# Rounding value's last block one unit later, splitting the second block sum one unit later, and storing the last tokens from one queue

## The chip, the core and the metric

The kernel runs on one NeuronCore of a Trainium2 chip. The metric is the device time of one execution in microseconds (us), lower is better. The engines are PE (matrix multiply), DVE (vector), ACT (scalar), POOL (GpSimd) and SP (which here only issues DMA transfers). PE writes to eight PSUM banks, `bank0` to `bank7`. ACT and SP issue DMAs, each on a queue of its own.

## What is computed

Three layers on 3072 tokens of width 384 (4 batches of 768 tokens, 8 heads of 48):

```
for t in range(S):                                   # delta-rule attention
    y[:, :, t] = einsum('bhd,bhde->bhe', q[:, :, t], state)
    v_old = einsum('bhde,bhd->bhe', state, k_n[:, :, t])
    state = state + bt * einsum('bhd,bhe->bhde', k_n[:, :, t], v[:, :, t] - v_old)
for e in range(4):                                   # mixture of 4 experts, all of them used
    out += p[:, e:e+1] * (maximum(x @ w1[e], 0) @ w2[e])
gate = 1 / (1 + exp(-(x @ w_gate)))                  # gated layer, hidden width 1536
return (gate * (x @ w_val)) @ w_out
```

## The kernel before

**Number format.** Every large matmul operand is kept as two fp32r numbers, a high part (rounded by an ACT copy) and a low part (the rest, a subtraction on DVE or POOL). A product is three matmuls: low by high, high by low, high by high (lines 1864, 1865, 1866, in the helper `three`).

**Attention** works in 12 windows of 256 tokens (two batches times 128 tokens, `NW` = 12). At the end of window w ACT rounds the window's result to `yhi` (two halves, o = 0 and 1) and DVE makes `ylo` (line 717). `store_y` (lines 392 to 401) stores both as `x_hi` and `x_lo` in HBM, and `load_x` (403) loads them back with rows as features, for the first half of expert 0, which PE computes one window later ("up", line 1020, then "down", line 1031). For the last window SP stores and loads only the high parts. The low parts are stored from ACT's queue (lines 622 to 629) and loaded from ACT's queue (line 654 on), into the memory of `ylo`. Behind the loads of the high parts SP issues two large loads, `x_first` (line 467, 768 KB each, in memory called `room`), the tokens of the first chunk of the next layer.

**The experts and the gated layer** work in units. A unit computes a 2 by 2 block product by the Strassen-Winograd scheme: 11 matmul triples into the banks BA to BE, whose operands A (weights) and B (tokens) are blocks or sums of blocks (S1 to S4, T1 to T4). ACT copies one bank into another where a sum is shared ("seeding": BA into BB gives `b_seeded`, BA into BC `c_seeded`, BC into BD `d_seeded`) and copies BE into `p5`, which DVE adds into BA and BD. Units 0 to 35 are expert units. From unit 36 (`NG`) they alternate: a gate unit (kind 0), whose four result blocks ACT turns into `gates` by a sigmoid, then a value unit (kind 1), whose four blocks DVE multiplies with the gates (`product`, line 1792, into `prod`, one buffer), ACT rounds to the high part in `hpool` (`out`, line 1640) and DVE subtracts for the low part (`low`, line 1785). Gate and value unit form a group of 256 hidden columns, 18 groups in all. Eight pieces of the previous group's product with `w_out` (six matmuls of 384 columns each) are spread over the next two units, pieces 0 to 3 in the gate unit, 4 to 7 in the value unit. A piece waits (line 1904) for the low parts of the previous group: 3 of the 4 for pieces 0 to 3, all 4 for pieces 4 to 7.

Beside that, each unit prepares weights for three units later: POOL makes the sums S1 to S4 (`add_gated`, lines 1511 to 1516), ACT rounds direct blocks and sums (`renew_gated`, after the second block), POOL subtracts (`low_gated`, line 1523).

**The turns.** The tokens of the gated layer are transposed out of `acc` in the units of `TURN`, six per 1024 tokens: units 29 to 34, then 35, 36, 38, 40, 42, 44, then 46 to 56 by twos. The third turn of each set yields two block sums, T3 and T2. POOL splits each in `split_total` (lines 1538, 1540) into one pair of buffers, `total_parts` (parts of `stage` and `room`), and SP stores them (`store_made`, line 1379, stores at 1390). The second split must wait until the stores of the first have read the buffers: `past(pool, total_out, 32 * (m - 1))`.

The order of the work on each engine is the order of the code; each engine goes through its own loop over the units and waits on semaphores.

## Time and profile before

| | us |
|---|---|
| median of 3 runs | 1618.57 (1617.37 to 1619.64) |
| the profiled execution | 1621.73 |
| its span, first to last instruction | 1619.9 |

| engine | busy us | share |
|---|---|---|
| PE | 1561.1 | 96% |
| DVE | 951.4 | 59% |
| ACT | 637.4 | 39% |
| POOL | 574.1 | 35% |

The mean granted clock of PE is 0.983 of full speed (2.4 GHz). Attention takes the first 478 us or so, the experts the time to about 1150 us, the gated layer the rest. PE's busy share says little by itself, as matmuls overlap and their ends are modelled; what counts is where PE waits, for what, and how far apart the starts of its matmuls are.

### The profile page before, as it was taken

What the parts mean: (1) busy time and instruction counts of PE and PEld (TensorE: products, weight loads), DVE (VectorE), ACT (ScalarE), POOL (GpSimd) and SP (SyncE); (2) the same over time, 40 slices, a digit from 0 to 9 for tenths busy, and PEclk for the clock granted to TensorE, in tenths of its full rate; (3) what the DMA queues carried; (4) which work ended last, traced back from release to release, by engine and by line L of the source; (5) the groups of instructions that cost most, each with busy time, mean ns of one, the idle gap of its engine ahead of it and who ended that gap; (6) DMA issues with size and microseconds to landing.
All of it is one profiled execution on the core that took longest, in us unless ns stands there. A gap on an engine that the chain in (4) does not pass through costs nothing.

```text
span 1619.9 us, 38148 instructions
## 1 busy us (share of the span) xinstructions
PE 1561.1 (96%) x15622; PEld 1387.5 (86%) x15622; DVE 951.4 (59%) x1685; ACT 637.4 (39%) x1233; POOL 574.1 (35%) x790
## 2 busy tenths in 40 slices
PE   6899999999989999999999999999999998999999
PEld 5788888888878989999999999999878887888888
DVE  5777888788633445555555555555555564555545
ACT  3343444444312333233332343233445544455452
POOL 4654544445305610003200131002455554544540
PEclk8899999999999999999999999999999999999999
DMA  6335443453348555033231141342432163323111
GB/s 144 69 84 143 115 102 94 113 119 80 86 152 299 185 169 175 8 110 95 101 118 53 66 137 51 96 141 90 156 118 89 52 191 118 98 86 133 55 34 39
DMA packets 212684, 176.69 MB, mean 109 GB/s; under 512 B 87040, under 2 KB 168320, under 8 KB 212512
## 3 DMA queue, kind: packets, MB, share of 16 engines
q1 hardware_dynamic: 210848, 173.47, 35.7%
q8 instruction: 125, 2.05, 0.5%
q10 hardware_dynamic: 1664, 0.79, 0.2%
q14 instruction: 47, 0.39, 0.1%
HBM read 134.90 MB, written 39.32 MB: 108 GB/s over the span
## 4 chain that ended last, share of the span: by engine, by line
PE 63%; DVE 3%; ACT 2%; POOL 1%; DMA 1%; issue 1%; SPq 0%; DVEq 0%; ACTq 0%; POOLq 0%
PE bank L1864 21%; PE bank L1866 21%; PE bank L1865 21%; DVE tb L1792 1%; DVE hpool L1785 1%; ACT hpool L1557 1%; DMA yc_lo<-room 1%; ACT bank L1557 1%; PE bank L1931 0%; POOL room L1540 0%; DMA xpool<-x_lo 0%; ACT wch L1557 0%; POOL wcl L1523 0%; POOL w2sl L1530 0%; POOL stage L1538 0%
## 5 line engine op out<-in xcount | busy, mean ns | idle before, releaser
L1864 PE MATMUL bank<-w2sl,hpool 128*128 128x384 f32 x864 | 290.9, 337 | 7.2 <-DVE hpool L1785 7.2
L1865 PE MATMUL bank<-w2sh,hpool 128*128 128x384 f32 x864 | 292.6, 339 | 0.0
L1866 PE MATMUL bank<-w2sh,hpool 128*128 128x384 f32 x864 | 292.0, 338 | 0.0
L1704 DVE SCALAR_TENSOR_TENSOR acc<-bank,pn,acc 128x384 f32<-128x384 f32 x312 | 188.8, 611 | 91.3 <-PE bank L1866 91.3
L1557 ACT ACTIVATE bank<-bank 128x512 f32<-128x512 f32 x216 | 125.7, 582 | 222.9 <-PE bank L1866 222.9
L1781 DVE SCALAR_TENSOR_TENSOR hpool<-bank,hpool 128x512 fp32r<-128x512 f32 x144 | 99.4, 692 | 145.0 <-ACT hpool L1638 145.0
L1864 PEld LDWEIGHTS bank<-w2sl,hpool 128*128 128x128 f32 x864 | 162.8, 188 | 25.4 <-DVE hpool L1785 8.4
L1865 PEld LDWEIGHTS bank<-w2sh,hpool 128*128 128x128 f32 x864 | 162.7, 188 | 18.0
L1638 ACT ACTIVATE hpool<-bank 128x512 fp32r<-128x512 f32 x144 | 86.0, 599 | 226.8 <-PE bank L1866 226.3
L1864 PE MATMUL bank<-xpool,wch 128*128 128x512 f32 x408 | 161.6, 396 | 5.4 <-ACT bank L1557 4.2
L1866 PEld LDWEIGHTS bank<-w2sh,hpool 128*128 128x128 f32 x864 | 162.7, 188 | 0.0
L1866 PE MATMUL bank<-xpool,wch 128*128 128x512 f32 x408 | 162.4, 398 | 0.0
L1865 PE MATMUL bank<-xpool,wcl 128*128 128x512 f32 x408 | 161.8, 397 | 0.0
L1776 DVE TENSOR_TENSOR bank<-bank,tb 128x512 f32<-128x512 f32 x144 | 100.7, 700 | 93.4 <-ACT bank L1557 93.3
L1523 POOL TENSOR_TENSOR wcl<-w1raw,wch 128x384 fp32r<-128x384 f32 x72 | 62.4, 887 | 223.2 <-ACT wch L1557 223.2
L1742 DVE TENSOR_TENSOR acc<-bank,acc 128x384 f32<-128x384 f32 x120 | 66.5, 555 | 84.0 <-PE bank L1866 84.0
L1470 POOL TENSOR_TENSOR wcl<-w1raw,wch 128x384 fp32r<-128x384 f32 (+1 forms) x24 | 21.1, 904 | 231.5 <-ACT wch L1557 231.5
L575 ACT ACTIVATE XY<-bank 128x256 f16<-128x256 f32 (+1 forms) x120 | 55.2, 472 | 116.9 <-DVE Yt L678 114.5
L1557 ACT ACTIVATE hpool<-tb 128x512 fp32r<-128x512 f32 x84 | 53.0, 631 | 103.0 <-DVE tb L1792 103.0
L1864 PEld LDWEIGHTS bank<-xpool,wch 128*128 128x128 f32 x408 | 77.0, 189 | 18.7 <-ACT bank L1557 7.6
L1866 PEld LDWEIGHTS bank<-xpool,wch 128*128 128x128 f32 x408 | 76.9, 188 | 16.6
L1865 PEld LDWEIGHTS bank<-xpool,wcl 128*128 128x128 f32 x408 | 77.0, 189 | 9.4
(204 smaller groups left out, 3380.3 us busy)
## 6 DMA issues: line engine op xcount, KB each, us to landing
w1raw<-in_moe_w_gate SPq DMA_DIRECT2D x18, 384.0 KB, 3.3
w1raw<-in_moe_w_val SPq DMA_DIRECT2D x18, 384.0 KB, 3.3
w1raw<-in_moe_w_out SPq DMA_DIRECT2D x18, 384.0 KB, 4.1
yc_hi<-stage SPq DMA_DIRECT2D x27, 256.0 KB, 4.0
brep<-in_beta SPq DMA_DIRECT2D x24, 256.0 KB, 5.7
xpool<-x_hi SPq DMA_DIRECT2D x22, 256.0 KB, 3.4
xpool<-x_lo SPq DMA_DIRECT2D x22, 256.0 KB, 4.1
k_raw<-in_k SPq DMA_DIRECT2D x12, 384.0 KB, 4.7
```

Source lines behind the costliest of these rows:

```text
L575: return nc.scalar.activation(dst, src, ACT.Copy, scale=scale)
L1470: last = nc.gpsimd.tensor_tensor(wc[1][:, j, at, :], raw, wc[0][:, j, at, :].bitcast(F32), ALU.subtract)
L1523: last = nc.gpsimd.tensor_tensor(wc[1][:, j, at, :], src, wc[0][:, j, at, :].bitcast(F32), ALU.subtract)
L1557: return nc.scalar.activation(dst, src, ACT.Copy)
L1638: nc.scalar.activation(h[:, n, 0, :], src[:, :], ACT.Relu).then_inc(qh_done, 1)
L1704: return nc.vector.scalar_tensor_tensor(out=rows, in0=src[:, 0:D], scalar=pn[:, tile, e:e + 1], in1=rows, op0=ALU.mult, op1=ALU.add)
L1742: nc.vector.tensor_tensor(rows, src[:, 0:D], rows, ALU.add).then_inc(q_done, 1)
L1776: nc.vector.tensor_tensor(t[:, :], t[:, :], p5, ALU.add).then_inc(done, 1)
L1781: nc.vector.scalar_tensor_tensor(out=h[:, n, 1, :], in0=src[:, :], scalar=0.0, in1=h[:, n, 0, :].bitcast(F32), op0=ALU.max, op1=ALU.subtra ...
L1864: mm(dst, stat[0], mov[1], start=first, stop=False, skip_group_check=True)
L1865: mm(dst, stat[1], mov[0], start=False, stop=False, skip_group_check=True)
L1866: return mm(dst, stat[0], mov[0], start=False, stop=last, skip_group_check=True)
```

## The change

Three parts. **Last tokens:** SP stores high and low parts of the last window too, each half after both are ready; ACT's four stores are gone, its four loads stay; and the two `x_first` loads wait until all loads of the last window's tokens have landed. **Second block sum:** the split and the stores of T2 are taken out of the third turn's unit u and put into unit u + 1, on POOL behind that unit's `add_gated` and `low_gated`, on SP behind its weight load; the load of the T2 block is allowed one unit later (`made`). **Value's last block:** ACT's rounding and DVE's subtraction of the fourth block leave the value unit and go into the next gate unit, on ACT behind the `b_seeded` and `p5` copies (`last_high`), on DVE behind the first piece's sum (`last_low`).

```diff
                 def store_y(w, o):
                     sp.wait_ge(yh_done, 2 * w + o + 1)
-                    if w < NW - 1:
-                        sp.wait_ge(yl_done, 2 * w + o + 1)
+                    sp.wait_ge(yl_done, 2 * w + o + 1)
                     for c in range(2):
                         tok = first_token(w, c)
-                        for src, dst in ((yhi[o], x_hi), (ylo[o], x_lo))[:1 if w == NW - 1 else 2]:
+                        for src, dst in ((yhi[o], x_hi), (ylo[o], x_lo)):
...
                 sp.wait_ge(u2_rdy, 2 * NW)
+                sp.wait_ge(x_in, 64 * (NW + 1))
                 for dst, src in zip(x_first, (x_hi, x_lo)):
...
-                    if step == "y" and w == NW - 1 and o == 1:
-                        for n in range(2):
-                            act.wait_ge(yl_done, 2 * w + n + 1)
-                            for c in range(2):
...
-                                act.dma_start(rows[:, :, tok:tok + P],
-                                              ylo[n][DP * c:DP * c + D, :, :].bitcast(F32)).then_inc(y_out[n], 16)
...
-            return FIRST_TURN[q][i]
+            return FIRST_TURN[q][i] + (n == T2)
...
-                    for n in TOTAL.get(i, ()):
+                    for n in TOTAL.get(i, ())[:1]:
+                        store_total2(s, n)
+
+                def store_total2(s, n):
+                    sp.wait_ge(t2_split, 2 * (4 * s + SPLIT[n]))
+                    for part in range(2):
+                        sp.dma_start(yc[part][s, :, n, :].bitcast(F32), total_parts[part].bitcast(F32))\
+                            .then_inc(total_out, 16)
...
+                    if u - 1 in TURN and TURN[u - 1][1] == 2:
+                        store_total2(TURN[u - 1][0], T2)
                     if u in TURN:
                         store_made(u)
...
                     if kind_of(u) == 0:
                         low_out((u - NG) // 2)
+                    if u - 1 in TURN and TURN[u - 1][1] == 2:
+                        split_total(TURN[u - 1][0], T2)
                     if u in TURN:
-                        for n in TOTAL.get(TURN[u][1], ()):
+                        for n in TOTAL.get(TURN[u][1], ())[:1]:
                             split_total(TURN[u][0], n)
...
                         copy(p5, BE[:, :]).then_inc(p5_copied, 1)
+                    if u > NG and kind == 0:
+                        last_high(g - 1)
                     act.wait_ge(u2_rdy, u + 1)
...
-                    out(3, BD, c22_rdy)
+                    if kind != 1:
+                        out(3, BD, c22_rdy)
+
+                def last_high(g):
+                    act.wait_ge(prod_done, 4 * (g - NG) + 4)
+                    copy(hpool[:, g % 2, 3, 0, :], prod).then_inc(qh_done, 1)
...
                         total(g - 1, 0)
+                        if u > NG:
+                            last_low(g - 1)
                         add_a()
...
                         product(3, BD, c22_rdy)
                         total(g - 1, 7)
-                        low(3, BD)
+
+                def last_low(g):
+                    dve.wait_ge(qh_done, 4 * g + 4)
+                    nc.vector.tensor_tensor(hpool[:, g % 2, 3, 1, :], prod, hpool[:, g % 2, 3, 0, :].bitcast(F32),
+                                            ALU.subtract).then_inc(ql_done, 1)
```

After the last unit `last_high` and `last_low` are called once more, for the last group.

How the instructions stand now, first on ACT where a value unit (37) ends and the next gate unit (38) begins. `hpool<-tb` is the rounding of a value block, `bank1<-bank0` the seeding of BB, `tb<-bank4` the copy of `p5`, `bank2<-bank0` the seeding of BC. Before:

```order
843 L1557 ACTIVATE wch<-w1raw 128x384
844 L1557 ACTIVATE wch<-w1raw 128x256
845 L1557 ACTIVATE wch<-sums 128x512
846 L1557 ACTIVATE hpool<-tb 128x512 x2
847 L1557 ACTIVATE bank1<-bank0 128x512
848 L1557 ACTIVATE tb<-bank4 128x512
849 L1557 ACTIVATE bank2<-bank0 128x512
```

And with the change:

```order
841 L1556 ACTIVATE wch<-w1raw 128x384
842 L1556 ACTIVATE wch<-w1raw 128x256
843 L1556 ACTIVATE wch<-sums 128x512
844 L1556 ACTIVATE hpool<-tb 128x512
845 L1556 ACTIVATE bank1<-bank0 128x512
846 L1556 ACTIVATE tb<-bank4 128x512
847 L1556 ACTIVATE hpool<-tb 128x512
```

The second of the two roundings went behind the copies into BB and `p5`, and now stands just ahead of the copy into BC.

Next POOL, at the third turn of the second set, gate unit 38 and value unit 39. `wcl` and `w2sl` are the low parts of weights, the pair `stage<-tb`, `room<-tb,stage` is one split. Before:

```order
310 L1523 TENSOR_TENSOR wcl<-sums,wch 128x512
311 L1530 TENSOR_TENSOR w2sl<-w1raw,w2sh 128x768
312 L1538 CAST stage<-tb 128x512
313 L1540 TENSOR_TENSOR room<-tb,stage 128x512
314 L1538 CAST stage<-tb 128x512
315 L1540 TENSOR_TENSOR room<-tb,stage 128x512
316 L1511 TENSOR_TENSOR sums<-w1raw 128x128
```

And with the change:

```order
312 L1535 CAST stage<-tb 128x512
313 L1537 TENSOR_TENSOR room<-tb,stage 128x512
314 L1508 TENSOR_TENSOR sums<-w1raw 128x128
315 L1509 TENSOR_TENSOR sums<-w1raw 128x128
316 L1511 TENSOR_TENSOR sums<-sums,w1raw 128x128
317 L1513 TENSOR_TENSOR sums<-w1raw,sums 128x128
318 L1520 TENSOR_TENSOR wcl<-w1raw,wch 128x384
319 L1520 TENSOR_TENSOR wcl<-w1raw,wch 128x256
320 L1520 TENSOR_TENSOR wcl<-sums,wch 128x512
321 L1535 CAST stage<-tb 128x512
322 L1537 TENSOR_TENSOR room<-tb,stage 128x512
```

The second split went behind the weight sums and low parts of unit 39, seven instructions later.

Last SP's queue at the end of attention. Before:

```order
178 L400 DMA x_hi<-yhi 48x4x128 x4
179 L416 DMA yhi<-x_hi 128x2x128
180 L416 DMA yhi<-x_hi 128x128
181 L416 DMA yhi<-x_hi 128x2x128
182 L416 DMA yhi<-x_hi 128x128
183 L468 DMA room<-x_hi 128x3x512
184 L468 DMA room<-x_lo 128x3x512
```

And with the change (the four stores ahead of these alternate in the same way):

```order
182 L399 DMA x_hi<-yhi 48x4x128
183 L399 DMA x_lo<-ylo 48x4x128
184 L399 DMA x_hi<-yhi 48x4x128
185 L399 DMA x_lo<-ylo 48x4x128
186 L415 DMA yhi<-x_hi 128x2x128
187 L415 DMA yhi<-x_hi 128x128
188 L415 DMA yhi<-x_hi 128x2x128
189 L415 DMA yhi<-x_hi 128x128
190 L468 DMA room<-x_hi 128x3x512
```

Four stores came over from ACT's queue. The large loads stand where they stood, but now behind a wait for the loads on both queues.

## Rows read from the trace of the kernel before

**Rows 1.** PE's waits, whole span: us in total, times, longest us.

```profile
PE bank L1864 <- DVE hpool L1785: 7.2, 3, 4.1
PE bank L1864 <- ACT bank L1557: 6.3, 14, 0.8
...
PE bank L1020 <- issue: 3.2, 1, 3.2
...
PE bank L1020 <- DVE hs_l L789: 1.9, 1, 1.9
```

**Rows 2.** Timeline of PE, end of attention: start us, us, engine, line, operation, idle before.

```profile
466.57 0.51 PE L1020 MATMUL bank<-ylo,w1half_h 128*128 128x256 f32 x1 [3.16 <-issue]
...
476.73 0.39 PE L1041 MATMUL bank<-room,w1half_h 128*128 128x512 f32 x1
```

**Rows 3.** Timeline of SP's queue there (issues, start and length).

```profile
436.82 0.47 SPq L400 DMA_DIRECT2D x_lo<-ylo  x1
439.06 1.30 SPq L413 DMA_DIRECT2D xs_h<-x_hi  x2
...
456.00 1.88 SPq L416 DMA_DIRECT2D yhi<-x_hi  x4
...
458.39 0.49 SPq L468 DMA_DIRECT2D room<-x_lo  x1
```

**Rows 4.** Timeline of ACT there: its stores and loads of low parts.

```profile
451.64 2.68 ACTq L628 DMA_DIRECT2D x_lo<-ylo  x4
...
459.04 2.37 ACTq L660 DMA_DIRECT2D ylo<-x_lo  x4
```

**Rows 5.** DMA issues, 455 to 470 us: count, KB each, median us to landing.

```profile
room<-x_lo SPq DMA_DIRECT2D x1, 768.0 KB, 7.2
...
yhi<-x_hi SPq DMA_DIRECT2D x2, 128.0 KB, 2.2
ylo<-x_lo ACTq DMA_DIRECT2D x2, 128.0 KB, 5.5
```

**Rows 6.** Windows: length, busy time (instructions) of PE, PEld, DVE, ACT, POOL, PEclk, DMA.

```profile
468.00:470.00 2.00, 2.00 (x11) 2.00 (x11) 0.42 (x1) 0.38 (x1) 0.00 (x0) 0.50 0.00 0
470.00:472.00 2.00, 2.00 (x18) 1.92 (x17) 0.44 (x2) 0.77 (x2) 0.00 (x0) 0.99 0.00 0
```

**Rows 7.** Timeline of POOL, second set's third turn: the split of T2.

```profile
1199.81 0.61 POOL L1538 CAST stage<-tb 128x512 fp32r<-128x512 f32 x1 [4.57 <-DMA yc_lo<-room]
```

**Rows 8.** Timeline of ACT there: the weight rounding of unit 39.

```profile
1204.07 0.83 ACT L1557 ACTIVATE wch<-w1raw 128x384 fp32r<-128x384 f32 x2 [3.84 <-POOL sums L1516]
```

**Rows 9.** Chain that ended last, in order of time: third product of a value unit.

```profile
1176.47 0.70 DVE tb L1792
...
1230.13 0.70 DVE tb L1792
...
1329.56 0.70 DVE tb L1792
...
1385.75 0.70 DVE tb L1792
```

**Rows 10.** Timeline of PE, a value unit's end and the next gate unit.

```profile
1388.69 0.33 PE L1864 MATMUL bank<-w2sl,hpool 128*128 128x384 f32 x1
...
1389.56 0.34 PE L1866 MATMUL bank<-w2sh,hpool 128*128 128x384 f32 x1
1390.32 0.50 PE L1864 MATMUL bank<-w1half_l,wch 128*128 128x512 f32 x1 [0.42 <-ACT bank L1557]
```

**Rows 11.** Timeline of ACT there: rounding the fourth block, seeding BB.

```profile
1389.15 0.63 ACT L1557 ACTIVATE hpool<-tb 128x512 fp32r<-128x512 f32 x1 [2.05 <-DVE tb L1792]
1389.69 0.58 ACT L1557 ACTIVATE bank<-bank 128x512 f32<-128x512 f32 x1
```

**Rows 12.** Timeline of DVE there: third low part, and the sum into BA.

```profile
1387.13 1.16 DVE L1785 TENSOR_TENSOR hpool<-tb,hpool 128x512 fp32r<-128x512 f32 x1 [0.70 <-ACT hpool L1557]
...
1392.00 0.70 DVE L1776 TENSOR_TENSOR bank<-bank,tb 128x512 f32<-128x512 f32 x1 [0.93 <-ACT bank L1557]
```

More of the change, by code:

```diff
@@ L621, in rec @@
                         copy(yhi[o][:, :, :], wide(rbank[o])).then_inc(yh_done, 1)
-                    if step == "y" and w == NW - 1 and o == 1:
-                        for n in range(2):
-                            act.wait_ge(yl_done, 2 * w + n + 1)
-                            for c in range(2):
-                                tok = first_token(w, c)
-                                rows = x_lo.rearrange("(j two d) n -> two d j n", two=2, d=D)[n]
-                                act.dma_start(rows[:, :, tok:tok + P],
-                                              ylo[n][DP * c:DP * c + D, :, :].bitcast(F32)).then_inc(y_out[n], 16)
                 def pre(step, w, p, which):
@@ L1386, in store_made @@
                                 .then_inc(direct_out, 16)
-                    for n in TOTAL.get(i, ()):
-                        sp.wait_ge(t2_split, 2 * (4 * s + SPLIT[n]))
-                        for part in range(2):
-                            sp.dma_start(yc[part][s, :, n, :].bitcast(F32), total_parts[part].bitcast(F32))\
-                                .then_inc(total_out, 16)
+                    for n in TOTAL.get(i, ())[:1]:
[5 more added lines that the diff above has]
+                            .then_inc(total_out, 16)
                 def store_out(g):
@@ L1692, in _ @@
                     unit(u)
+                last_high(NALL - 1)
             @block.vector
@@ L1854, in _ @@
                     unit(u)
+                last_low(NALL - 1)
                 for k in range(8):
```

## The prediction

> **What bounds the kernel now.** I read the waits of PE first, since PE is busy nearly all the time and an engine beside it matters only where PE waits for it. Four entries stand out [rows 1]: the gated layer's matmuls wait 7.2 us for DVE's low parts in 3 places (the longest 4.1) and 6.3 us for ACT's bank copies in 14 places; at the end of attention the half expert's matmuls wait 3.2 us (put down to "issue") and 1.9 us for `hs_l`. The three parts of the change meet exactly these, so the next views are the timelines of the engines on both sides of each. Outside these places the change moves nothing that PE waits for, and PE's own matmuls stay as many.
>
> **Last tokens (A).** The 3.2 us end at 466.57, when the first matmul that reads the last window's tokens (`ylo`) starts [rows 2]. It waited for ACT's loads of the low parts: issued from 459.04 in 2.37 us [rows 4], landing 5.5 us after issue, where SP's loads of the same size took 2.2 [rows 5]. The difference is the two large loads that SP put in at about 458 [rows 3].
>
> With the change SP issues eight stores. It can begin when the first low half is ready, as ACT did at 451.64 [rows 4]. An issue takes 1.88 / 4 = 0.47 us [rows 3], so the eighth starts 7 x 0.47 = 3.3 us later, at 454.9. From the last store's issue to the loads behind it took 439.06 - 436.82 = 2.24 us in the window before [rows 3], so the loads start at 457.2 instead of 456.0: this part costs 1.2 us. The Trainium skill ("DMA: Bandwidth & Descriptors", "Issuing engines are not separate DMA queues") says that issuing from several engines saves only the sequencer's issue time; by that rule alone, one queue for all stores is 1.2 us worse and A would be a loss of 1.2. But the rows show more: ACT's four loads, 2.37 us of issue, have their last start at about 459.0, and with the large loads behind them I take 2.2 us to landing, not 5.5 (the row without large loads in the way is the nearer one): 461.2, and 0.2 for the wake-up, 461.4. With 5.5 it would be 464.7, the lower bound.
>
> Would PE be there? It came to this wait at 466.57 - 3.16 = 463.4 [rows 2]. The 1.9 us for `hs_l` before it [rows 1] go too: ACT was issuing its four stores from 451.64 for 2.68 us [rows 4] while the rounding of the first hidden block stood behind them. So PE arrives at 461.5 at the latest, and the first matmul starts there: **5.1 us** earlier. Behind the long wait PE also ran at a granted clock of 0.50, that is 1.2 GHz, with 11 matmuls in 2 us against 18 at 2.4 GHz just after [rows 6]; from 466.57 to 470 that is 3.4 x 7/18 = **1.3 us**, which I count as gained because the long idle stretch ahead of it is gone. A = 6.4, between 1.9 (landing 5.5, no clock) and 6.4.
>
> The cover that could go: the large loads start at 461.4 and a little, the second about 0.9 us later, and land 7.2 us after issue at worst [rows 5], at 469.5. Their first use is 476.73 - 466.57 = 10.2 us behind the first of these matmuls [rows 2], 8.9 at full clock, so at 470.4. Hidden, with 0.9 to spare. SP's partial stores behind them have no reader near.
>
> **Second block sum (B).** In the third turn's gate unit POOL stands 4.57 us idle ahead of the split of T2, until the stores of T3 have read the buffers [rows 7]. Behind it on POOL stand the weight sums of the next value unit; ACT, at its rounding of these weights, waits 3.84 us for them [rows 8], and behind that rounding stands the rounding of the third value block, whose low part the next piece on PE needs. That is the 2.7 and the 4.1 us of [rows 1]. The price is read from the spacing of equal steps, which takes in whatever else such a wait costs: four undisturbed gate-value pairs take 1329.56 - 1230.13 = 99.43 us, 24.86 each; the two pairs around the first place take 1230.13 - 1176.47 = 53.66, so 3.94 too long, and those around the second 1385.75 - 1329.56 = 56.19, 6.47 too long [rows 9]. With the weight sums ahead of the split, these start when the T3 split ends, sooner than now by the 4.57 us and by the T2 split itself, so ACT's 3.84 us go with room to spare. The T2 split then stands behind the low parts of the weights, where T3's stores have long landed; the sums it holds up are those of the following gate unit, whose rounding on ACT comes a whole unit after this one. SP stores T2 a unit later, and the loads of that set are not read before the next set opens, ten units on. For the first set (units 31, 32) POOL has nothing else to do, nothing changes. B = 3.94 + 6.47 = **10.4**, at least the bare waits, 2.7 + 4.1 = 6.8.
>
> **Value's last block (C).** At the end of a value unit ACT rounds the fourth block at 1389.15, which needs DVE's last product, and only then copies BA into BB at 1389.69 [rows 11]. PE, whose next matmul needs this copy, starts it at 1390.32, 0.76 us after the one before, where six matmuls of that kind start every (1389.56 - 1388.69) / 5 = 0.17 us; and it takes 0.50 us instead of the 0.39 that its line has as mean, so the next comes 0.11 later too [rows 10]. Lost: 0.76 - 0.17 + 0.11 = 0.70 us. There are 14 such waits [rows 1], 13 of 0.42 and one of 0.8: 13 x 0.70 + 1.07 = 10.2. The two places of B have the same wait hidden under the longer one (the 24.86 contains it): 1.4 more. C = **11.6**. The copy into BB then has only BA to wait for, whose matmuls end well over 1 us before PE needs it.
>
> What is late next? The moved rounding stands just ahead of the copy into BC, and the moved low part ahead of DVE's sum into BA. That sum now runs 1392.00 to 1392.70 [rows 12]; PE reads it after four triples of 512 columns (0.17 x 512 / 384 = 0.23 a matmul) and a piece, at 1390.32 + 12 x 0.23 + 0.11 + 6 x 0.17 = 1394.2, so 1.5 us to spare. Its last wait stays the copy into BC, behind which the moved low part (0.7 us, ready to start a little before that copy ends) can hold it up by some 0.1 us: hidden. The low part itself is needed only by piece 4, a unit later. The other candidate is the third low part: it ends at 1387.13 + 1.16 = 1388.29 [rows 12], and the first piece that needs it starts at 1388.69 [rows 10]: 0.4 us to spare, and both hang on the same matmuls, so the change leaves this margin as it is. As a bound below I take half of C, 5.8.
>
> **Sum.** 6.4 + 10.4 + 11.6 = 28.4 us. The rows come from an execution of 1621.73 us (span 1619.9), so 1593.3 on its own scale; it lies 3.2 above the median of the runs, 1618.57, and against that the change gives **1590.2**. All lower bounds together, 1.9 + 6.8 + 5.8 = 14.5, would give 1604; runs of the kernel before scatter by 1.2 to either side.
>
> **Rivals.** *The wait moves on instead of vanishing.* DVE's low parts next to POOL take 1.16 us [rows 12]; if they slip by more than the 0.4 us margin when the units become shorter, PE waits at the first piece in each gate unit and C is mostly given back: 6.4 + 10.4 + about 2 = 19, 1599.5. For it: the margin is the smallest here, and POOL's weight work is beside it. Against: nothing in that chain is moved. The Trainium skill ("SBUF — State Buffer", "Who interferes with whom") says that a DVE instruction with two SBUF inputs and a GpSimd instruction reading SBUF block one another fully; by that rule the moved low part could wait out a whole POOL subtraction, which would show as a late sum into BA; no row of before shows that place.
>
> *A gives back most:* the loads on ACT's queue stay slow, or the large loads come late and PE waits for `room` instead: A = 1.9, sum 23.9, 1594.7.
>
> *Slower:* the moved low part holds up DVE's sum into BA in each of the 17 gate units after a value unit. This costs nothing until the sum is 1.4 us later than I put it; to eat 28.4 us over 17 units it must be 1.4 + 28.4 / 17 = 3.1 us later. At 4 us late the loss is 17 x 2.6 = 44, net 16 slower: 1634. Against it: the longest instruction that could stand ahead of it on DVE is 1.16 us.
>
> *It does not do what it says:* the T2 split still waits for stores in its new place, or PE is held by something that the shares hide, and the stalls only swap names: within 0.2% of 1618.6.
>
> **How the numbers follow.** Forecast (all three parts near their sums) 0.66; the wait moves on 0.15; A gives back 0.12; no change 0.04; slower 0.03. The range goes from 1587 (sum plus the scatter and the 15th, smaller wait) to 1601, which takes in the first two rivals. What a measurement of this kernel can tell from no change is about 0.2%, 3 us; faster than that 0.93, same 0.04, slower 0.03.
>
> **What would show it.** Right: PE's list of waits has no entry of several us for DVE's low parts and no 14 waits of 0.42 for ACT's copies; gate-value pairs of 24.2 us while turns go on, all alike; POOL not idle ahead of a split for T3's stores; the first matmul on the last tokens at about 461.5 with the clock staying near 1.00, and ACT's loads landing in some 2.2 us. Wrong: pairs still above 24.6, a new wait of PE for the sum into BA (line 1783 of the changed code), for `hpool` at the first piece, or for `room` at the first chunk's first matmul (line 1041 of the kernel before).

## The result, and the profile after

| medians | before, us | changed, us (lowest to highest) | ratio (95% interval) |
|---|---|---|---|
| first timing, 4 runs each | 1619.11 | 1591.35 (1590.11 to 1599.94) | 0.9839 (0.9803 to 0.9876) |
| second timing, 9 and 4 runs | 1618.39 | 1591.74 (1589.19 to 1596.91) | 0.9837 (0.9816 to 0.9858) |
| the profiled executions | 1621.73 | 1591.28 | |
| their spans | 1619.9 | 1589.5 | |

The forecast was 1590.2, in a range of 1587 to 1601. The mean granted clock went from 0.983 to 0.990.

PE's waits over the whole span of the changed kernel (us in total, times, longest), the answer to [rows 1]. The matmul lines 1020 and 1864 are now 1012 and 1878, the low parts (1785) 1792:

```profile
PE bank L1012 <- issue: 2.7, 1, 2.7
...
PE bank L1878 <- DVE hpool L1788: 0.7, 1, 0.7
...
PE bank L1878 <- DVE hpool L1792: 0.4, 1, 0.4
```

The 14 waits for ACT's bank copies and the long waits for low parts are gone, and so is the wait for `hs_l` (the low part of the half expert's hidden block). Of the four entries two have left something: the wait for the last tokens, 2.7 us where it was 3.2, and the shortest of the three waits for low parts, 0.4 us in the last group, as before. The 0.7 us for line 1788 stood in the kernel before too.

DVE's timeline, third product of a value unit, nine gate-value pairs apart (start us, us), the answer to [rows 9]:

```profile
1167.93 0.69 DVE L1799 TENSOR_TENSOR tb<-bank,gates 128x512 f32<-128x512 f32 x1 [0.17 <-PE bank L1880]
...
1385.52 0.69 DVE L1799 TENSOR_TENSOR tb<-bank,gates 128x512 f32<-128x512 f32 x1 [0.23 <-PE bank L1880]
```

217.59 / 9 = 24.18 us for a pair, with no long one between, although both places whose long pairs [rows 9] priced lie in this stretch. POOL there, from the split of T3 to that of T2:

```profile
1184.75 1.30 POOL L1537 TENSOR_TENSOR room<-tb,stage 128x512 fp32r<-128x512 f32 x1
1186.00 0.46 POOL L1508 TENSOR_TENSOR sums<-w1raw 128x128 f32<-128x128 f32 x1
...
1195.76 0.60 POOL L1535 CAST stage<-tb 128x512 fp32r<-128x512 f32 x1
```

The weight sums start as the T3 split ends, and the T2 split follows seven instructions later without an idle time in brackets: T3's stores have long landed.

A value unit's end and the next gate unit, first on PE ([rows 10]):

```profile
1388.46 0.33 PE L1878 MATMUL bank<-w2sl,hpool 128*128 128x384 f32 x1
...
1389.33 0.33 PE L1880 MATMUL bank<-w2sh,hpool 128*128 128x384 f32 x1
1389.51 0.39 PE L1878 MATMUL bank<-w1half_l,wch 128*128 128x512 f32 x1
```

The matmul that needs the copy into BB comes 0.18 us behind the one before it, where it was 0.76. ACT ([rows 11]):

```profile
1387.97 0.58 ACT L1556 ACTIVATE bank<-bank 128x512 f32<-128x512 f32 x1 [1.10 <-PE bank L1880]
...
1389.15 0.62 ACT L1556 ACTIVATE hpool<-tb 128x512 fp32r<-128x512 f32 x1
```

The copy now starts 1.5 us ahead of its reader, and the rounding of the fourth block follows 1.2 us later. DVE ([rows 12]):

```profile
1386.90 1.16 DVE L1792 TENSOR_TENSOR hpool<-tb,hpool 128x512 fp32r<-128x512 f32 x1 [0.70 <-ACT hpool L1556]
...
1390.18 0.68 DVE L1861 TENSOR_TENSOR hpool<-tb,hpool 128x512 fp32r<-128x512 f32 x1
1391.09 0.70 DVE L1783 TENSOR_TENSOR bank<-bank,tb 128x512 f32<-128x512 f32 x1 [0.23 <-ACT bank L1556]
```

Line 1861 is the moved low part, 1783 the sum into BA. The third low part ends at 1388.06, 0.40 us ahead of the first piece at 1388.46: the margin that the prediction named, unchanged.

The end of attention, on PE ([rows 2]), SP ([rows 3]) and ACT ([rows 4]):

```profile
457.83 0.36 PE L1012 MATMUL bank<-ylo,w1half_h 128*128 128x256 f32 x1 [2.65 <-issue]
...
467.94 0.39 PE L1033 MATMUL bank<-room,w1half_h 128*128 128x512 f32 x1
```

```profile
446.87 0.32 SPq L399 DMA_DIRECT2D x_hi<-yhi  x1
...
450.24 0.46 SPq L399 DMA_DIRECT2D x_lo<-ylo  x1
452.44 1.88 SPq L415 DMA_DIRECT2D yhi<-x_hi  x4
457.81 0.37 SPq L468 DMA_DIRECT2D room<-x_hi  x1
```

```profile
452.45 1.97 ACTq L652 DMA_DIRECT2D ylo<-x_lo  x4
```

Both queues' loads start in the same moment, 452.44 and 452.45. Their landing, from the DMA issues between 440 and 470 us (count, KB each, median us), the answer to [rows 5]:

```profile
room<-x_lo SPq DMA_DIRECT2D x1, 768.0 KB, 6.9
...
yhi<-x_hi SPq DMA_DIRECT2D x2, 128.0 KB, 2.8
ylo<-x_lo ACTq DMA_DIRECT2D x2, 128.0 KB, 3.2
...
ylo<-x_lo ACTq DMA_DIRECT2D x2, 64.0 KB, 3.4
```

PE needs the last of ACT's four, one of 64 KB, issued at 453.93: it landed 3.8 us later, just ahead of PE's first matmul on `ylo`.

And the windows there (the last three numbers are the granted clock, the DMA share and GB/s), the answer to [rows 6]:

```profile
456.00:458.00 2.00, 0.17 (x1) 0.20 (x2) 0.00 (x0) 0.00 (x0) 0.00 (x0) 1.00 0.41 120
458.00:460.00 2.00, 2.00 (x16) 2.00 (x16) 0.41 (x1) 0.38 (x1) 0.00 (x0) 0.83 0.48 85
460.00:462.00 2.00, 2.00 (x11) 2.00 (x11) 0.44 (x2) 0.38 (x1) 0.00 (x0) 0.50 1.02 368
```

PE still stood idle ahead of the last tokens, and its clock still fell to 0.50 behind that, with 11 matmuls in 2 us as before.

To find where the time went, the span is cut at three places that every kernel has: the start of the second-last copy into `yhi` (the end of attention proper), the first matmul on `ylo`, and the first transposition of the turns in unit 29. The pieces, read from the timelines of ACT and PE, for each kernel that follows, one profile each. All are in us; the pairs are gate-value pairs while turns go on, and a long pair is what two pairs around its place take, less one of the others:

| kernel | attention ends at | from there to first `ylo` | first `ylo` to first `room` | end of attention to turns | turns to the end | long pairs, and the other pairs |
|---|---|---|---|---|---|---|
| before | 450.29 | 16.28 | 10.16 | 601.44 | 568.17 | 28.81, 31.33; 24.86 |
| before, again | 443.57 | 17.09 | 9.95 | 602.54 | 568.79 | 30.33, 30.37; 24.86 |
| changed | 445.47 | 12.36 | 10.11 | 597.70 | 546.33 | none; 24.17 |
| changed, again | 444.94 | 12.40 | 8.78 | 596.13 | 546.33 | none; 24.17 |
| last tokens alone | 441.14 | 12.62 | 10.17 | 598.26 | 566.60 | 28.99, 29.56; 24.86 |
| second sum alone | 449.48 | 17.04 | 10.79 | 603.15 | 557.77 | none; 24.85 |
| last block alone | 448.98 | 17.33 | 10.16 | 602.71 | 556.61 | 29.14, 29.55; 24.17 |
| gate alone | 445.19 | 12.97 | 8.71 | 597.21 | 567.30 | 29.71, 29.54; 24.85 |
| stores alone | 446.04 | 14.37 | 11.28 | 600.45 | 569.91 | 31.40, 30.49; 24.86 |
| rounding alone | 444.91 | 17.34 | 10.64 | 603.09 | 557.20 | 29.41, 29.85; 24.17 |
| own buffers | 440.18 | 17.20 | 10.15 | 602.80 | 557.32 | none; 24.85 |
| filled wait | 444.23 | 12.97 | 8.79 | 597.29 | 546.28 | none; 24.17 |
| high parts first | 445.93 | 9.97 | 8.79 | 594.08 | 546.29 | none; 24.17 |
| the same, timed | 445.03 | 10.71 | 8.75 | 594.50 | 546.37 | none; 24.17 |

Between the two profiles shown, 21.84 us went behind the first turn, 3.74 between attention and the turns, and 4.82 inside attention, where the change touches nothing.

### The profile page after: what moved, and what is told of

Same layout as the page of the kernel before. It is cut to its first block, busy times and chain, and to the rows that moved or that the text cites. A ratio compares the mean times of both kernels' runs of the same rounds, so it can differ in the third digit from the quotient of the medians.

```text
span 1589.5 us, 38151 instructions
## 1 busy us (share of the span) xinstructions
PE 1546.2 (97%) x15622; PEld 1380.0 (87%) x15622; DVE 950.3 (60%) x1685; ACT 638.3 (40%) x1233; POOL 576.9 (36%) x790
## 4 chain that ended last, share of the span: by engine, by line
PE 69%; DVE 0%; DMA 0%; ACT 0%; SPq 0%; issue 0%
PE bank L1879 23%; PE bank L1880 23%; PE bank L1878 23%; PE bank L1945 0%; DMA xpool<-x_lo 0%; SPq L1312 0%; DVE xpool L1706 0%; DVE hpool L1719 0%; ACT hpool L1580 0%; DVE hpool L1727 0%; SPq L1321 0%; DVE hpool L1792 0%; DVE tb L1799 0%; DVE hpool L1788 0%; ACT hpool L1556 0%
## 5 line engine op out<-in xcount | busy, mean ns | idle before, releaser
L542 POOL TENSOR_TENSOR XY<-Ah,c 32x256 f16<-32x256 f16 x94 | 71.1, 756 | 33.4 <-DVE Ah L767 25.3
```

The source lines that it names most:

```text
L542: last = nc.gpsimd.tensor_tensor(XY[which][quarter(b), :, 0, :], Ah[p][quarter(b), half(which), quarter(b)], mask, ALU.mult)
```

## The experiments

**The three parts, each alone on the kernel before,** timed together in 5 rounds against a median of 1616.84 us (20 runs).

The last tokens:

```diff
-                    if w < NW - 1:
-                        sp.wait_ge(yl_done, 2 * w + o + 1)
+                    sp.wait_ge(yl_done, 2 * w + o + 1)
...
+                sp.wait_ge(x_in, 64 * (NW + 1))
                 for dst, src in zip(x_first, (x_hi, x_lo)):
```

> The first part of the change alone (all eight stores on SP, large loads behind the last tokens' loads). Theory: 3.7 us less than before, all of it between the last rounding of attention's result and the first chunk of the next layer: from the first of the last two yhi copies to the first matmul on ylo 12.4 us instead of 16.3, no wait for hs_l, idle 2.65 ahead of it and a clock of 0.50 for some 3 us behind it still. The three waits for DVE's low parts (7.2 us) and the 14 for ACT's copies stay. Rival: the 4.8 us by which attention ended sooner in the profile of the changed kernel belong to this part too; then about 8.5 us less, and the last yhi copies at about 446 instead of 451 us.

Measured: 1610.40 us (12 runs), ratio 0.9958 (0.9939 to 0.9978), so 6.4 us less, with an interval of 3.6 to 9.9 that holds the theory's 3.7 and the rival's 8.5 alike. By the table the end of attention to the turns took 598.26, 3.2 to 4.3 us less than in the two profiles of before. Behind the turns it took 566.60, and the 1.6 us less there are the long pairs, which came out shorter in this profile without a change to their code. The rival is answered by the kernel before, once more, below.

The second block sum:

```diff
+                    if u - 1 in TURN and TURN[u - 1][1] == 2:
+                        split_total(TURN[u - 1][0], T2)
                     if u in TURN:
-                        for n in TOTAL.get(TURN[u][1], ()):
+                        for n in TOTAL.get(TURN[u][1], ())[:1]:
```

> The second part alone (second block sum split and stored a unit later). Theory: 10.4 us less than before; the waits of 2.7 and 4.1 us for DVE's low parts gone, gate-value pairs of 24.86 us throughout, and 16 waits of 0.42 for ACT's copies instead of 14. Rival: the bare waits are the price, 6.8 us less, and the pairs at the two places stay longer than 24.86 by 1 to 2 us.

Measured: 1606.25 us (8 runs), ratio 0.9937 (0.9915 to 0.9959), 10.6 less. The interval, 6.6 to 13.7, would just allow the rival's 6.8; the pairs do not. PE's waits of this kernel for ACT's copies:

```profile
PE bank L1871 <- ACT bank L1564: 7.1, 16, 0.8
```

The long pairs are gone, the other pairs stay at 24.85. The waits for the copy are 16 now and not 14: those two places had them under the longer wait, as the prediction had assumed for its last 1.4 us.

Value's last block:

```diff
+                    if u > NG and kind == 0:
+                        last_high(g - 1)
...
-                    out(3, BD, c22_rdy)
+                    if kind != 1:
+                        out(3, BD, c22_rdy)
...
+                        if u > NG:
+                            last_low(g - 1)
```

> The third part alone (value's last block rounded in the next gate unit). Theory: 10.2 us less than before: no waits for ACT's copies, pairs of 24.17 us while turns go on, and the two waits of 2.7 and 4.1 us for DVE's low parts where they were. Rival: the freed time is taken by the third low part at the first piece, with less than half of it gained, 5 us, and short new waits for hpool in each gate unit.

Measured: 1606.75 us (7 runs), ratio 0.9941 (0.9916 to 0.9966), 10.1 less. PE's waits here have no entry for ACT's copies, and keep the long ones:

```profile
PE bank L1879 <- DVE hpool L1793: 7.2, 3, 3.7
```

All pairs but the two long ones take 24.17 while turns go on, which is 0.69 less than before's 24.86. The three medians together give 6.4 + 10.6 + 10.1 = 27.1, and the whole change 27.8 in the first timing and 26.7 in the second. The intervals of these medians are several us wide; the profiles say it more sharply. From the turns to the end the second and third part alone saved 568.17 - 557.77 = 10.4 and 568.17 - 556.61 = 11.6, together 22.0, and the whole change 21.84. The parts add up, and neither gives back what the other won.

**The kernel before, once more.**

> The kernel before once more, for where attention ends. Theory (the 4.8 us in attention are chance, of the clock granted there): the last yhi copy between 445 and 452 us, with the difference in stretches whose granted clock is below 1.00. Rival (the change makes attention faster): again at 451 us or later.

Measured: 1616.67 us. Attention ended at 443.57 instead of 450.29 with the very same code. So the 4.8 us between the two profiles inside attention need no effect of the change: the end scatters by more than that. As the theory had it, the end goes, roughly, with the granted clock on the way: over the first 440 us its mean was 0.96 in the profile that ended at 450.29, 0.97 in this one, and 0.98 in the one that ended first of all, at 440.18 (the kernel called "own buffers" in the table). The windows of the first and the last of these:

```profile
0.00:440.00 440.00, 406.31 (x9794) 357.56 (x9795) 339.66 (x703) 180.25 (x411) 220.79 (x362) 0.96 0.44 103
```

```profile
0.00:440.00 440.00, 408.15 (x9944) 359.55 (x9946) 342.23 (x709) 180.72 (x413) 224.48 (x364) 0.98 0.44 106
```

Why the clock differs was not tried. The long pairs differ too between the two profiles of this kernel, 30.33 and 30.37 instead of 28.81 and 31.33, with nearly the same sum.

**What the last tokens' gain is made of.** Of that part the wait ahead of the large loads alone:

```diff
                 sp.wait_ge(u2_rdy, 2 * NW)
+                sp.wait_ge(x_in, 64 * (NW + 1))
```

> On the kernel before, only the new wait ahead of the two large loads; ACT keeps its four stores. From the first of the last two yhi copies to the first matmul on ylo (16.3 to 17.3 us in four profiles with the old order, 12.4 and 12.6 with the first part of the change): if the large loads are what slows ACT's loads, these land after some 3.3 us and not 5.5, and the distance is about 14.2; the wait of 1.8 us for hs_l stays. Rival, the stores are what counts: 16.3 or more, as before.

Measured: 1611.44 us, beside 1617.26 of the kernel before. PE's timeline, and the DMA issues from 440 to 470 us:

```profile
450.21 0.39 PE L1021 MATMUL bank<-xs_l,w1half_h 128*128 128x256 f32 x1 [1.88 <-DVE hs_l L790]
...
458.16 0.28 PE L1021 MATMUL bank<-ylo,w1half_h 128*128 128x256 f32 x1
```

```profile
ylo<-x_lo ACTq DMA_DIRECT2D x2, 128.0 KB, 2.2
```

The loads landed in 2.2 us, sooner than the expected 3.3, and the distance is 12.97 instead of 14.2. The wait for `hs_l` stays, since ACT still issues its stores ahead of the rounding. The wait for the last tokens is gone, in part because PE came later: behind the `hs_l` wait its clock fell, and the last load had landed 1.0 us before PE was there.

```profile
452.00:454.00 2.00, 2.00 (x9) 2.00 (x9) 0.71 (x2) 0.38 (x1) 0.00 (x0) 0.50 0.72 194
```

From the end of attention to the turns it took 597.21, as little as with the whole part.

The other way round, the stores on one queue without that wait:

```diff
-                        for src, dst in ((yhi[o], x_hi), (ylo[o], x_lo))[:1 if w == NW - 1 else 2]:
+                        for src, dst in ((yhi[o], x_hi), (ylo[o], x_lo)):
```

> On the kernel before, only the eight stores on SP's queue; the large loads go out as they did, right behind SP's loads of the high parts. If moving the stores is enough, ACT's loads are issued as early as SP's own and ahead of the large loads, and the distance from yhi to the first matmul on ylo is about 13, with no wait for hs_l. Rival, the large loads still run beside ACT's loads and slow them to 5.5 us: about 14.8.

Measured: 1618.20 us beside 1617.26. The `hs_l` wait is gone here, and PE stands 4.63 us at the next place. The distance is 14.37, near the rival's 14.8 and not the 13 that the moved stores alone should have given:

```profile
460.41 0.55 PE L1011 MATMUL bank<-ylo,w1half_h 128*128 128x256 f32 x1 [4.63 <-issue]
```

```profile
room<-x_lo SPq DMA_DIRECT2D x1, 768.0 KB, 8.8
...
ylo<-x_lo ACTq DMA_DIRECT2D x2, 64.0 KB, 4.3
```

600.45 to the turns is 2.2 under the mean of 602.62 of the six profiles with the old order (before twice, and the second sum, last block, rounding and own buffers alone), against 5.4 for the gate (the new wait) alone and 5.3 for the two together. So the gate alone gives the gain of this part, as far as one profile of each shows; two profiles of one kernel differ here by 1.1 and 1.6 us. The stores on one queue take away a wait that PE would otherwise spend a moment later.

**What the last block's gain is made of.** Only ACT's rounding moves, DVE's low part stays in the value unit:

```diff
+                    if u > NG and kind == 0:
+                        last_high(g - 1)
...
-                    out(3, BD, c22_rdy)
+                    if kind != 1:
+                        out(3, BD, c22_rdy)
```

> On the kernel before, only ACT's rounding of the fourth block moved; DVE's low part stays at the end of the value unit, where it now waits for that rounding. If the copy into BB behind the rounding is the whole cause, the pairs take 24.17 us as with the whole third part, and no waits for ACT's copies are left. Rival, DVE now stands still at the low part, late for the first piece's sum and for the sum into BA: pairs of 24.4 us or more and a new wait of PE for one of these.

Measured: 1607.04 us beside 1617.26; pairs of 24.17, and 557.20 from the turns to the end, where moving both gave 556.61. PE's waits have no entry for ACT's copies and no new one. ACT's move alone gives the part, within the 0.6 us between these two, most of which are the long pairs. DVE's move changes the order without a gain that can be seen.

**Is it the wait for the stores, or POOL's own work, that made the long pairs?** T2 is split in its old place, but into memory of its own, so that nothing waits for T3's stores. Its low part is written over the sum itself, so in this kernel T4 is computed from the low part of T2 instead of T2.

```diff
-                    past(pool, total_out, 32 * (m - 1))
+                    past(pool, OUT[n][0], 32 * (OUT[n][1] * s + OUT[n][2] - 1))
...
+                    parts = second_parts if n == T2 else total_parts
```

> On the kernel before, the second block sum is split at its old place but into memory of its own (its high part in a free part of w1raw, its low part in place), so that it does not wait for the stores of the first; it takes no computation away. If that wait on transfers is the cause, POOL is not idle ahead of the split and the two long pairs of 28.8 to 31.3 us take 24.86 like the others, 9 to 11 us less in all. Rival, the place of the split ahead of the weight sums is the cause: the pairs stay 1 us or more too long.

Measured: 1602.12 us beside 1617.26, of which the table puts 568.17 - 557.32 = 10.9 us behind the turns (the rest is attention, which ended early in this profile); all pairs 24.83 to 24.86. POOL's timeline at the place of [rows 7]:

```profile
1186.41 0.61 POOL L1544 CAST w1raw<-tb 128x512 fp32r<-128x512 f32 x1
1187.10 1.29 POOL L1546 TENSOR_TENSOR tb<-tb,w1raw 128x512 fp32r<-128x512 f32 x1
1188.35 0.47 POOL L1516 TENSOR_TENSOR sums<-w1raw 128x128 f32<-128x128 f32 x1
```

The split stands ahead of the weight sums as before and delays them by its own 1.9 us, and costs PE nothing. The long pairs were the wait for the transfers alone.

**Does the idle time make the slow clock?** The changed kernel, with 20 matmuls that nobody reads put ahead of the wait for the last tokens:

```diff
+                            if m == NW - 1:
+                                pe.wait_ge(qk_done, 4 * NW)
+                                for _ in range(20):
+                                    mm(bank[1][:, 0:2 * P], w1h[0][:, 0, 0:P],
```

> On the changed kernel, 20 matmuls of no use (256 columns, operands that lie there) on PE while it waits for the last tokens, about 2.4 us for the 2.65 us of idle time; their result is not read. If the idle time is what the clock falls for, the first matmul on ylo comes as before (12.4 us behind yhi) and the first on room 8.8 us behind that instead of 10.1, the clock at 1.00 there. Rival, the clock falls all the same, or the filling comes out longer than the wait: 10.1 us again, or a distance over 12.6.

Measured: 1590.72 us beside 1614.90 of the kernel before. PE's timeline, and a window behind the wait:

```profile
453.80 2.52 PE L1005 MATMUL bank<-xs_h,w1half_h 128*128 128x256 f32 x20
457.20 0.39 PE L1017 MATMUL bank<-ylo,w1half_h 128*128 128x256 f32 x1 [0.89 <-DMA ylo<-x_lo]
```

```profile
460.00:462.00 2.00, 2.00 (x17) 1.92 (x16) 0.85 (x2) 0.50 (x3) 0.00 (x0) 1.00 0.99 350
```

PE ran on at 2.4 GHz and needed 8.79 us to the first use of `room`, not 10.11. So the slow stretch costs 1.3 us, as the prediction had priced it. That the filling kept the clock up is not shown by this one profile, as the clock also stayed up without it in the changed kernel's second profile (below). The first matmul on `ylo` came 12.97 us after the copy, over the 12.6 that the rival named. That was not the filling, which ended 0.89 us before: PE waited for a load of the low parts that landed later here.

**The high parts first.** In the changed kernel SP stores the four high parts before the low ones, the loads of the high parts wait for these four stores alone, and half of the low parts is loaded from SP's queue:

```diff
+                def store_last():
+                    for part, (done, halves, dst) in enumerate(((yh_done, yhi, x_hi), (yl_done, ylo, x_lo))):
+                        for o in range(2):
+                            sp.wait_ge(done, 2 * (NW - 1) + o + 1)
...
-                            act.wait_ge(y_out[o], 64 * NW)
-                        for o in range(2):
+                        act.wait_ge(y_last[1], 64)
+                        for o in range(1, 2):
```

> On the changed kernel, the last window's stores with the four high ones first (they need not wait for the low parts), the high loads behind these alone, and the low loads half on SP, half on ACT. Theory: the low loads can start at 6.2 us behind yhi instead of 7.0 and land with fewer beside them, so the first matmul on ylo comes at 10.3 instead of 12.4, PE's idle time falls from 2.65 to 0.7, and with it the slow clock behind it may go (another 1.3). Rival, the transfers take as long in any order: 11.7 or more.

Measured: 1588.12 us beside 1614.90; 9.97 us to the first matmul on `ylo`, clock 1.00 behind it. It was then timed, with the changed kernel beside it, against a median of 1618.39 us (9 runs):

> The changed kernel with the high parts stored first and their loads let go by those stores alone, now timed. Theory (the boundary's rest is the wait on the low parts' stores, the landing of loads that start together, and the slow clock behind the idle stretch): from the second-last high part's copy to the first matmul on the low parts about 10 us instead of 12.4, granted clock 1.00 behind it, from that copy to the first transpose of the turns 594 us instead of 597.7, and a median 3 to 4 us under that of the changed kernel timed beside it, about 0.982 of the kernel before. Rival (the single look was a chance of the granted clock): both stand within 1 us of each other.

Measured: 1586.32 us (1581.54 to 1588.41, 5 runs), ratio 0.9794 (0.9775 to 0.9813). PE's timeline and the DMA issues:

```profile
455.74 0.36 PE L1021 MATMUL bank<-ylo,w1half_h 128*128 128x256 f32 x1 [0.21 <-issue]
```

```profile
yhi<-x_hi SPq DMA_DIRECT2D x2, 128.0 KB, 2.3
...
ylo<-x_lo ACTq DMA_DIRECT2D x1, 128.0 KB, 2.5
```

> The changed kernel once more, to be set beside the version with the high parts first. Theory: 0.984 of the kernel before, within 0.002; from the second-last high part's copy to the first transpose of the turns 597.7 us within 0.5, from there to the end 546.3 within 0.3; the copy itself starts anywhere between 440 and 451 us, since the granted clock of attention scatters whatever the kernel. Rival (the change makes attention itself shorter): the copy starts at 445.5 or before, and the kernel before beside it later than 449.

Measured: 1591.74 us (4 runs), ratio 0.9837 (0.9816 to 0.9858). PE's timeline and a window of the changed kernel's second profile:

```profile
457.34 0.36 PE L1012 MATMUL bank<-ylo,w1half_h 128*128 128x256 f32 x1 [2.23 <-issue]
```

```profile
460.00:462.00 2.00, 2.00 (x18) 1.92 (x17) 0.85 (x2) 0.51 (x3) 0.00 (x0) 1.00 1.00 372
```

The version with the high parts first is the fastest of all, 5.4 us under the changed kernel by the medians of this timing, where 3 to 4 were expected; the two intervals do not meet, but nearly. The profiles bear out about half of it: 594.08 and 594.50 to the turns against 597.70 and 596.13 are 2.6 us on average, and behind the turns all four are alike. The rest is within the scatter of single runs (6.9 and 7.7 us from lowest to highest).

The expected 597.7 us for the changed kernel was missed, by 1.6: here the clock stayed at 1.00 behind an idle time of 2.23 us, where it fell behind 2.65. Whether attention itself ends sooner with the change stays open. Its end lies between 444.2 and 445.9 in the five profiles that hold all three parts and between 440.2 and 450.3 in the nine others, so the mean has hardly moved (445.1 against 445.5).

## Why the prediction was right, and what was off

**Second block sum: right, in cause and size.** Forecast 10.4; alone it gave 10.6 by medians (interval 6.6 to 13.7) and 568.17 - 557.77 = 10.4 by the profiles. That the wait for T3's stores was the cause is shown by the kernel with memory of its own. The price read from the spacing of equal steps was the good one; the bare waits (6.8) would have been too little. It is not a fixed price: the long pairs, taken over their neighbours, are worth 8.8 to 12.2 us in the seven profiles that have them, with the same code for this turn. That forecast and profile agree to 0.1 us is no proof of precision, as both read the same profile of before; what is shown is that the whole excess over the other pairs went.

**Value's last block: right.** Forecast 0.70 us at each of the ends of value units, 11.6 in all; measured 0.69 a pair, 568.17 - 556.61 = 11.6 by the profiles and 10.1 by medians (its interval is 4 us wide to either side). "The two places of B have the same wait hidden under the longer one" showed as 16 waits in place of 14 with the second part alone. Only ACT's half of the edit earned it, which the prediction did not tell apart.

**Last tokens: the mechanism right, the size off.** Forecast 6.4. The two profiles shown gave 3.74; the three profiled kernels that hold this part, with the stores and loads of the change (changed twice, last tokens alone), have a mean of 597.36 to the turns against 602.62, so 5.3; the timing of the part alone 6.4. That this timing meets the forecast is in part luck, as its interval is 3.6 to 9.9.

Step by step: the loads were to start 457.2 - 450.29 = 6.9 us after the second-last high part's copy, and started 6.97 after it. "With the large loads behind them I take 2.2 us to landing" failed: the two of 128 KB took 3.2, and the last, of 64 KB, 3.8. The cause is one that the prediction made itself: it let SP's and ACT's loads wait for the same stores, so that both queues start together, where before ACT's came 3 us behind SP's. In the kernel with the gate alone, whose ACT loads start at 453.62 behind SP's at 451.00, the same loads landed in 2.2. So the first matmul came 12.4 us after that copy and not 461.5 - 450.29 = 11.2. The 0.2 for the wake-up stands in no row; 0.09 lay between the last landing and that matmul.

The clock's "1.3 us, which I count as gained because the long idle stretch ahead of it is gone" was right as a price, and wrong as a certainty: an idle stretch of 2.2 to 2.7 us is left, and the clock fell behind it in one profile of the changed kernel and did not in the other. Loads of 2.2 us would not have closed this stretch either. PE was to come to the wait 11.2 us after the copy, and came 457.83 - 2.65 - 445.47 = 9.7 after it, because the prediction took only the `hs_l` wait itself off PE's way. Behind that wait PE had run at 0.50 in the profile of before, and this slow stretch, 1.4 us of loss, went with it. PE between the `hs_l` wait and the last tokens, before and changed:

```profile
457.00:459.00 2.00, 2.00 (x10) 2.00 (x10) 0.42 (x1) 0.46 (x2) 0.00 (x0) 0.50 0.68 193
```

```profile
450.00:452.00 2.00, 2.00 (x15) 1.92 (x14) 0.85 (x2) 0.62 (x2) 0.00 (x0) 1.00 0.74 184
```

**The sum.** With 5.3 in place of 6.4 it is 27.3, and the medians gave 27.8 and 26.7, with intervals of 20 to 32 and 23 to 30. The profile pair's own 30.4 holds the 4.8 of chance in attention; a reader who had set the forecast against that pair would have found 28.4 too small, and against the repeated profile of before (1614.9 to 1589.5, 25.4) too large.

**The rivals.** *The wait moves on* fell: the third low part kept its 0.40 us. By the rule of the Trainium skill ("SBUF — State Buffer", "Who interferes with whom") a DVE instruction with two SBUF inputs, as the moved low part is, and a POOL instruction that reads SBUF contend for a shared pair of ports, an exclusive lock. The trace agrees, from the other side. POOL's timeline beside the moved low part (1390.18, 0.68 us on DVE):

```profile
1389.78 0.47 POOL L1509 TENSOR_TENSOR sums<-w1raw 128x128 f32<-128x128 f32 x1
1390.20 0.97 POOL L1511 TENSOR_TENSOR sums<-sums,w1raw 128x128 f32<-128x128 f32 x1
```

POOL's sum took 0.97 where its neighbour took 0.47, and POOL had the time. The side that the prediction feared shows too: two of the 18 moved low parts took 1.51 us instead of 0.68, longer than the 1.16 that it took as the longest on DVE. Both lie beside a subtraction of POOL, that of the moved T2 split. The first of them, on POOL and on DVE:

```profile
1196.45 1.29 POOL L1537 TENSOR_TENSOR room<-tb,stage 128x512 fp32r<-128x512 f32 x1
```

```profile
1196.77 1.51 DVE L1861 TENSOR_TENSOR hpool<-tb,hpool 128x512 fp32r<-128x512 f32 x1
1198.21 0.69 DVE L1783 TENSOR_TENSOR bank<-bank,tb 128x512 f32<-128x512 f32 x1
```

So two parts of the change met there, at a price that fitted into the 1.5 us to spare: the sum into BA never became PE's wait, and *slower* fell too. That the change *does not do what it says* fell with the first timing. *A gives back most* fell by half: 5.3 lies between its 1.9 and the forecast's 6.4, nearer the latter. By the rule of the Trainium skill ("DMA: Bandwidth & Descriptors", "Issuing engines are not separate DMA queues") a second issuing engine saves issue time alone, which the prediction had priced from its rows at 1.2 us here. The trace agrees on that: SP's loads started 6.97 us after the copy instead of 456.00 - 450.29 = 5.71. It did not decide the part, since what counted was which loads stood ahead of which.

## What to carry to other kernels

Price a wait in a steady pipeline by the spacing of equal steps with and without it, not by the idle time shown; here the one gave 10.4, which all went, and the other 6.8. Hold large transfers back until the small ones that somebody waits for have landed: one wait on SP's queue gave all of that part that can be seen. When a forecast takes a landing time from a row, ask whether the change makes two queues start in the same moment, and compare profiles piece by piece between places that every version has, since a stage that nothing touched can differ by more than the edit is worth.

## What the runs showed of the hardware

- Loads of 128 KB landed in 2.2 us when the other queue's loads started 2.6 us before them (gate alone), in 2.8 and 3.2 when eight loads of two queues started in the same moment (changed), and in 5.5 when two loads of 768 KB had gone out just ahead of them (before). Where the large loads were issued behind them (stores alone), the last one, of 64 KB and 0.4 us ahead of the first large load, took 5.7; the other of 64 KB, issued 1.4 us ahead, took 3.0.
- The clock behind an idle PE is not settled by the code: 1.00 behind 2.23 us of idle time and 0.50 behind 2.65 us, with the same instructions. Nor does the length of the idle time settle it: behind the wait for `hs_l` the clock fell to 0.50 after 1.88 us (before) and stayed at 1.00 after 1.99 us (own buffers).
- The end of attention scattered from 440.2 to 450.3 us over kernels with the same attention code, 6.7 us between two profiles of one kernel. It goes, roughly, with the mean granted clock of the first 440 us, 0.98 for the earliest end and 0.96 for the latest; what sets the clock there was not tried.
